# Moving a head's transposes and values against the products of a feed-forward layer, and a shorter rhythm for the weight pairs

**Trace summary.** One profiled execution on the slowest core, in us unless ns is written; L12 is line 12 of the kernel. 1 busy time (PEld: TensorE's weight loads), 2 busy tenths in 40 slices (PEclk: granted clock), 3 DMA queues, 4 the chain that ended last, 5 costly groups with the idle time before them and its releaser, 6 DMA issues.

```text
span 1145.2 us, 18247 instructions
## 1 busy us (share of the span) xinstructions
PE 1112.4 (97%) x6167; PEld 1016.3 (89%) x6167; DVE 888.2 (78%) x1244; ACT 555.9 (49%) x1210; POOL 581.9 (51%) x463
## 2 busy tenths in 40 slices
PE   8799999999999999999999999999999999999997
PEld 7699999999999999999999998888888888888886
DVE  7698698788787897896895527469878788897678
ACT  7674555565565564654563325524534344345330
POOL 5785565565665664664654514237333454334234
PEclk9899999999999999999999999999999999999999
DMA  9441244443443544452425117666678666667555
GB/s 276 129 140 59 88 166 148 159 163 125 172 166 124 173 149 168 156 172 68 165 86 198 51 47 263 196 192 194 195 265 267 194 193 192 196 217 244 153 163 166
DMA packets 84875, 190.06 MB, mean 166 GB/s; under 512 B 5952, under 2 KB 11072, under 8 KB 84800
## 3 DMA queue, kind: packets, MB, share of 16 engines
q1 hardware_dynamic: 67648, 151.29, 41.4%
q10 hardware_dynamic: 17152, 37.75, 9.5%
HBM read 147.07 MB, written 41.94 MB: 165 GB/s over the span
## 4 chain that ended last, share of the span: by engine, by line
PE 78%; DVE 14%; issue 5%; ACT 2%; DMA 0%; POOL 0%; POOLq 0%; DVEq 0%; SPq 0%; ACTq 0%
PE p_y L1275 6%; PE p_y L1287 6%; PE p_y L1285 6%; PE p_y L1286 6%; PE p_h L1255 6%; PE p_y L1276 6%; PE p_y L1277 6%; PE p_h L1257 6%; PE p_h L1256 6%; PE p_pair L1287 3%; PE p_h L1287 3%; PE p_pair L1286 3%; PE p_pair L1285 3%; PE p_h L1285 3%; PE p_h L1286 3%
## 5 line engine op out<-in xcount | busy, mean ns | idle before, releaser
L576 POOL TENSOR_TENSOR gs_lo<-hidden,gs_hi 128x1024 fp32r<-128x1024 f32 x60 | 154.5, 2579 | 273.8 <-ACT gs_hi L793 273.8
L493 POOL TENSOR_TENSOR g_lo<-g_raw,g_hi 128x384 fp32r<-128x384 f32 x112 | 121.4, 1084 | 182.1 <-ACT g_hi L667 182.0
L1275 PE MATMUL p_y<-g_hi,w_hi 128*128 128x384 f32 x512 | 176.0, 344 | 0.1
L1276 PE MATMUL p_y<-g_lo,w_hi 128*128 128x384 f32 x512 | 173.0, 338 | 0.0
L1277 PE MATMUL p_y<-g_hi,w_lo 128*128 128x384 f32 x512 | 173.0, 338 | 0.0
L1255 PE MATMUL p_h<-x_hi,w_hi 128*128 128x384 f32 x504 | 171.3, 340 | 0.0
L1257 PE MATMUL p_h<-x_hi,w_lo 128*128 128x384 f32 x504 | 168.9, 335 | 0.0
L1256 PE MATMUL p_h<-x_lo,w_hi 128*128 128x384 f32 x504 | 168.8, 335 | 0.0
L667 ACT ACTIVATE g_hi<-g_raw 128x384 fp32r<-128x384 f32 x128 | 66.8, 522 | 173.6 <-DVE g_raw L931 172.7
L1285 PE MATMUL p_y<-gs_hi,down_ring 128*128 128x512 f32 x336 | 130.9, 390 | 1.0 <-DVE rest L1052 1.0
L1287 PE MATMUL p_y<-gs_hi,down_ring 128*128 128x512 f32 x336 | 130.7, 389 | 0.0
(11 more groups left out here) (156 smaller groups left out, 2622.9 us busy)
## 6 DMA issues: line engine op xcount, KB each, us to landing
up_ring<-pairs SPq DMA_DIRECT2D x84, 512.0 KB, 3.8
down_ring<-pairs SPq DMA_DIRECT2D x84, 512.0 KB, 3.8
pairs<-pair_split ACTq DMA_DIRECT2D x16, 1024.0 KB, 5.0
qkv_raw<-qkv SPq DMA_DIRECT2D x28, 576.0 KB, 3.9
qkv_other<-qkv SPq DMA_DIRECT2D x28, 576.0 KB, 3.8
pairs<-pair_split ACTq DMA_DIRECT2D x16, 768.0 KB, 3.7
w_ring<-weights SPq DMA_DIRECT2D x16, 512.0 KB, 5.2
w_raw<-halves ACTq DMA_DIRECT2D x16, 512.0 KB, 5.8
```

What stands on the lines that cost most here:

```text
L493: pool.tensor_tensor(g_lo[:, f % GRING, :], g_raw[:, f % 2, :], g_hi[:, f % GRING, :], ALU.subtract).then_inc(g_lo_done, 1)
L576: pool.tensor_tensor(gs_lo[:, j], source, gs_hi[:, j], ALU.subtract).then_inc(gs_lo_pool, 1)
L1275: pe.matmul(o, w_hi[:, f, cols], g_hi[:, s, :], start=(f == 0), stop=False)
L1276: pe.matmul(o, w_hi[:, f, cols], g_lo[:, s, :], start=False, stop=False)
```

**Starting point.**

| what | before |
|---|---|
| median of 3 runs | 1147.04 us (1145.81 to 1147.33) |
| profiled execution, its own time | 1147.18 us |
| its span in the trace | 1145.2 us |
| TensorE busy | 1112.4 us (97%) |
| VectorE busy | 888.2 us (78%) |
| ScalarE busy | 555.9 us (49%) |
| GpSimd busy | 581.9 us (51%) |
| mean granted clock of TensorE | 0.995 of full speed |
| TensorE busy, each 100 us from 100 to 500 us | 97.8, 97.9, 96.5, 98.0 us |
| VectorE busy in the same stretches | 80.1, 79.0, 83.7, 84.0 us |
| clock granted in the same stretches | 1.00 |

**Task.**

```python
# attention in chunks of 32 queries: 8 memory keys, 16 keys to the left, 8 to the right
scores = scale * np.matmul(q_c, k_full.transpose(0, 1, 3, 2))
scores = scores - np.max(scores, axis=-1, keepdims=True)
a = np.exp(scores)
a = a / (np.sum(a, axis=-1, keepdims=True) + 1e-09)
out[:, :, c_start:c_end] = np.matmul(a, v_full)
...
# batch 4, heads 8, 768 tokens, head size 64: x is 3072 tokens x 512
h = x @ w_in                                   # 512 -> 2048
g = np.maximum(h, 0.0) + alpha * np.minimum(h, 0.0)
x = g @ w_out                                  # 2048 -> 512
h = x @ w_in2
g = h * (1.0 / (1.0 + np.exp(-1.702 * h)))
out = g @ w_out2
```

**Change tried.** The transposes of a head go from the end of its third step after the scores to the middle of the fourth; its values from the middle of the fifth to ahead of that step's last chunk. VectorE normalises a head before it sums the one before it, and splits the turned rows at the start of the fourth step in place of late in the third. Weight pairs begin nine steps apart, and within a pair the load, the sums, the first split and the first store each stand a step later, while the second split and the second store keep their steps.

```diff
@@ -70,7 +70,7 @@
 PERIODS = SPANS * PARTS
 PRODUCTS = 7
 UNITS = PARTS * 2 * 2
-UNIT_EVERY = 10
+UNIT_EVERY = 9
 UP_RING, DOWN_RING = 4, 4
 PERIOD = []
 for _j in range(PRODUCTS):
@@ -82,7 +82,7 @@
 WEIGHT_OF = [0, 1, 4, 3, 5, 2, 6]
 
 SCORES_AT = [2, 5, 8, 11, 14, 17, 20, 23]
-TURN_LAG, VALUE_LAG = 3, 5
+TURN_LAG, VALUE_LAG = 4, 5
 HALF = NW // 2
 LAST_UP = STEPS.index(("up", FB - 1))
 NEXT_GROUP_AT = LAST_UP + 2
@@ -516,12 +516,12 @@
                 pool.tensor_tensor(blocks[:, target, :], blocks[:, a, :], blocks[:, b, :], op).then_inc(unit_summed, 1)
 
             def unit(u, step):
-                if step == 4:
+                if step == 5:
                     sum_unit(u, 4, 0, 3, ALU.add, 0)
                     sum_unit(u, 6, 1, 0, ALU.subtract, 0)
-                if step == 5:
+                if step == 6:
                     sum_unit(u, 5, 4, 1, ALU.subtract, 1)
-                if step == 6:
+                if step == 7:
                     sum_unit(u, 7, 2, 5, ALU.subtract, 3)
 
             def mix_x(s):
@@ -706,15 +706,15 @@
                               pair_split[:, 0:last - first, :, :].bitcast(F32)).then_inc(unit_stored, DMA)
 
             def unit(u, step):
-                if step == 1:
+                if step == 2:
                     load_unit(u)
-                if step == 5:
+                if step == 6:
                     split_unit(u, 0, 3)
-                if step == 7:
+                if step == 8:
                     store_unit(u, 0, 3)
                 if step == 9:
                     split_unit(u, 3, 7)
-                if step == UNIT_EVERY + 1:
+                if step == UNIT_EVERY + 2:
                     store_unit(u, 3, 7)
 
             def split_xs(s, j):
@@ -972,19 +972,21 @@
                                   pair_split[:, 0:last - first, 0, :], ALU.subtract).then_inc(unit_lo_done, 1)
 
             def unit(u, step):
-                if step == 6:
+                if step == 7:
                     split_unit(u, 0, 3)
-                if step == UNIT_EVERY:
+                if step == UNIT_EVERY + 1:
                     split_unit(u, 3, 7)
 
             def tile(t, attention, first=False, units=()):
                 g0 = HEADS * t + HEADS
                 for k, (kind, f) in enumerate(FIRST_STEPS if first else STEPS):
                     if attention:
+                        for h in after(k, 2):
+                            normalise(g0 + h, probs)
+                        for h in after(k, TURN_LAG):
+                            split_turned(g0 + h)
                         for h in after(k, VALUE_LAG):
                             sum_head(g0 + h, h, t + 1)
-                        for h in after(k, 2):
-                            normalise(g0 + h, probs)
                     if kind == "up":
                         leaky(FB * t + f, f, first)
                     if attention and not first and k == 0:
@@ -993,8 +995,6 @@
                         if first and g_lo_at(b) == k:
                             split_g(FB * t + b, b)
                     if attention:
-                        for h in after(k, TURN_LAG):
-                            split_turned(g0 + h)
                         for h in first_mask(k) if first else after(k, 0):
                             mask_scores(g0 + h, (t + 1) % TPB, scores, p_score)
                         for h in splits(k - 1):
@@ -1234,7 +1234,7 @@
                                      pt[:, w].rearrange("p a q -> p (a q)"), start=True, stop=True)
                 last.then_inc(head_ready, 1)
 
-            def up(t, f, first=False, chunks=range(KC), between=()):
+            def up(t, f, first=False, chunks=range(KC), turns=(), heads=()):
 
                 n = FB * t + f
                 pe.wait_ge(w_lo_done, f + 1)
@@ -1243,7 +1243,9 @@
                 elif not (first and f < AHEAD):
                     pe.wait_ge(g_done, n + 1)
                 for c in chunks:
-                    for g, h in between if c == KC // 2 else ():
+                    for g in turns if c == KC // 2 else ():
+                        turn(g)
+                    for g, h in heads if c == KC - 1 else ():
                         values(g, h)
                     if f == 0:
                         if first:
@@ -1258,7 +1260,7 @@
                 if KC - 1 in chunks:
                     last.then_inc(h_ready, 1)
 
-            def down_first(t, f, first=False, between=()):
+            def down_first(t, f, first=False, turns=(), heads=()):
 
                 n = FB * t + f
                 if first and f == 0:
@@ -1345,14 +1349,13 @@
             def tile(t, attention, first=False):
                 g0 = HEADS * t + HEADS
                 for k, (kind, f) in enumerate(FIRST_STEPS if first else STEPS):
+                    turns = [g0 + h for h in after(k, TURN_LAG)] if attention else []
                     heads = [(g0 + h, h) for h in after(k, VALUE_LAG)] if attention else []
                     if kind == "up":
-                        up(t, f, first, [KC - 1] if first and f < AHEAD else range(KC), heads)
+                        up(t, f, first, [KC - 1] if first and f < AHEAD else range(KC), turns, heads)
                     else:
-                        down_first(t, f, first, heads)
+                        down_first(t, f, first, turns, heads)
                     if attention:
-                        for h in after(k, TURN_LAG):
-                            turn(g0 + h)
                         for h in first_scores(k) if first else after(k, 0):
                             score(g0 + h, h)
```

**Outcome.** Change in run time: +1.0%.

The changed kernel takes 1158.43 us (median of 4 runs, 1157.55 to 1159.74) against 1146.42 us before (4 runs). The ratio is 1.0105, with a 95% interval of 1.0088 to 1.0123: slower by 12 us. The profiled execution took 1157.55 us, with a span of 1155.6 us. The two profiled executions lie 10.4 us apart, the medians 12.0 us; what follows from traces explains the 10.4 us.

The account below looks back on a forecast made before the run. The prediction took TensorE to bound the stage that the change touches. Its sum was 1147.0 - 12.0 (transposes) - 3 (early waits) + 2 (new waits at the values) = 1134.0 us, range 1128 to 1145.

Parts of the forecast that it names:

- The 12.0 us of waits at the transposes: TensorE's 18 waits for VectorE's normalised rows, from 100 to 600 us, at most 1.4 us each, should go: 12.0 us saved.
- The other reason given: On VectorE, normalising before the sum of the head before, 0.95 us of work, helps bring the rows earlier against the transposes.
- What is given back: At the values, 2.6 us after their transposes in place of 3.15: 2 us of new waits.
- 3 of the 8.2 us of waits before 100 us: Four early waits of TensorE's transposes: 3 us saved, since one of 5.3 us is mostly beyond two microseconds.
- The strongest way to the other side: VectorE falls behind at 16 pairs, values or scores wait: 16 to 20 us, 1150 us; slower by over 0.2% given 0.12.

**Why the prediction was wrong.**

The main cause: VectorE's normalising of a head ahead of the sum of the head before, once the transposes stand half a step later. It makes TensorE's scores wait for that sum. With only this order undone the kernel took 1145.6 us in place of 1158.4 us, 12.9 us less, and the time that TensorE lost in long gaps ahead of the scores fell from 23.4 to 3.1 us. With the pairs ten steps apart, and transposes and values as changed, the same edit is worth 12.7 us (1151.2 and 1138.6 us). In the kernel before, with the transposes at their old place, the changed order alone cost nothing (1146.7 us). The second cause is the nine-step rhythm: 7.2 us with the changed order, 7.0 us with the old one.

The steps of the change add up, measured one upon the other: before 1146.4 us; transposes half a step later 1144.9; values a quarter step later as well 1138.6; normalising first as well 1151.2; nine-step rhythm as well, the whole change, 1158.4.

Point by point:

- *The 12.0 us of waits at the transposes go, because they stand half a step later and their rows come earlier.* They went; with the part that the ends of other matmuls hide they were 15.5 us in tiles 1 to 6. But the half step alone did it: in the kernel before with only that changed, the transposes lost 4.1 us in place of 24.6, all in the first tile, and the time was 1144.9 us. The other reason given, that normalising first brings the rows earlier, was wrong: in the kernel before with only that order changed the time was 1146.7 us, ratio 1.0008, because the transposes also wait for the sum, which then comes last. The profile's list had named only the normalised rows, and the code of the transposes has both waits.
- *What is given back is 2 us, at the values.* This is the step that failed: it took VectorE's sum of a head as work that nothing near waits for, and gave the scores no wait at all. The scores of the head after next need that sum, since they write into the same banks. Before, the transposes stood between and took that wait for them, with the scores 28 ns behind the last of them. With the transposes moved away the scores are the first to need the sum, just when it was put behind the normalising and its values a quarter step later. This term is 23.4 us and was not in the prediction's sum of times. The values' own term was 3.4 us ahead of them and 1.5 us between their matmuls, for 2 us forecast.
- *3 of the 8.2 us of waits before 100 us are saved.* One wait of 3.9 us is left at the transposes. With the hidden part the transposes lost 9.2 us in the first tile before and 4.1 us after, but there too 6.2 us came at the scores.
- *The strongest way to the other side: the rhythm costs 16 to 20 us, by VectorE falling behind, 1150 us.* The side was right, the weight wrong. With the ten-step rhythm back the kernel took 1151.2 us in place of 1158.4, so the rhythm costs 7 us. How it costs is read from traces and not tested by itself. With nine steps ScalarE, not only VectorE, is held up: from 100 to 600 us it waits 14 us for a store to land and 12 us at the operation behind that store, and with ten steps neither wait is there. The larger cost, the order, was counted as a gain.

The kernel before, where the transposes wait and the scores follow right behind them:

```profile
228.81 0.55 PE L1217 MATMUL p_pair<-ident,prob_rows 96*128 96x96 f32 x4 [1.42 <-DVE prob_rows L897]
229.14 0.28 PE L1196 MATMUL p_pair<-qk_hi 128*96 128x128 f32 x1
```

Two things more that the forecast did not see: products that follow lone transposes restart slowly, some 4 us in all (last section), and the split of the turned rows, now ahead of VectorE's other work, leaves it idle ahead of that split for 33.6 us in place of 15.3 us (from 100 to 600 us). What the latter costs by itself was not tried.

**What to carry to other kernels.**

In the profile a wait for several things shows under one name only, and here that wasn't always the last of them. Before moving the instruction that carries it, list every semaphore it waits for and every later instruction that needs the same things, because the next in line takes over each wait. Swapping two operations on an engine helps only if something waits for one of them alone; here the consumer of both gained nothing (ratio 1.0008) and, once it had moved away, the consumer of the second lost 12.9 us. A background job whose period is a multiple of the foreground's meets it at the same point each time: against heads every three steps, pairs nine steps apart cost 7 us more than pairs ten steps apart. Part of that may come from the distance between a store and the next write into its buffer, which was one step with nine and two with ten; no run here parts the two.

**What the runs showed of the hardware.**

A group of small matmuls among large ones cost a restart here. In the changed kernel the second product after transposes starts 257 ns after the first (median), in place of 174 ns; after scores it is 228 ns, after values 202 ns. The changed kernel:

```profile
223.21 0.49 PE L1217 MATMUL p_pair<-ident,prob_rows 96*128 96x96 f32 x4
223.49 0.42 PE L1257 MATMUL p_h<-x_hi,w_hi 128*128 128x384 f32 x1
223.75 0.34 PE L1258 MATMUL p_h<-x_lo,w_hi 128*128 128x384 f32 x1
```

Before, 48 of 56 groups of transposes were followed by scores; now all 56 are followed by products, which is 48 x 83 ns = 4.0 us (47 and 3.9 us behind 64 us). The gaps inside the groups of transposes and scores shrank by 2.7 us at the same time, so the restart doesn't decide the result.

VectorE's normalising multiply (L897) depends on what GpSimd is doing when it begins. In all eight kernels, from 100 to 600 us, each multiply that began with GpSimd between operations took 0.69 us, even where a GpSimd operation began right after it; each one that began during a GpSimd operation ended 0.54 to 0.55 us after the end of that operation, whatever it was. At 228.05 us in the changed kernel it began during this one, which ended at 228.76 us, and took 1.25 us:

```profile
227.75 1.01 POOL L493 TENSOR_TENSOR g_lo<-g_raw,g_hi 128x384 fp32r<-128x384 f32 x1
```

The Trainium skill states in "SBUF — State Buffer", SBUF: two separate sides, that a VectorE operation with two inputs in SBUF and a GpSimd operation that reads SBUF share a port pair, which the one that starts first holds for its whole instruction while the other waits. This trace agrees, by the numbers above. It isn't what made the change slow: the multiply took 0.96 us on average after and 0.93 us before.
